# Solving pair 0 alone in PSUM, and shifting by one pair which two pairs each later solve takes

## The diff under test

The first solve takes the matrices of pair 0 alone. Their copies go into `inv_rows`, whose other 16 lanes are zeroed; one transpose makes an SBUF copy of the columns, and another puts the matrix into two PSUM banks, where the solve updates it. Every later solve n takes pairs 2n-1 and 2n, so the GpSimd solves become six, of pairs (1, 2) to (9, 10), and of pair 11 with lanes that no longer matter; the first of the six stands in the lead-in. The dummy products between the steps of the first solve are gone; the ones at the very start are twice as many with half the columns, into another bank. The lead-in is in a new order on every engine, the scaling of pair 3 moves from GpSimd to VectorE, and the first loads are issued in another order. The list below leaves out the new lead-in of ScalarE, the count of constants and the memset that zeroes `inv_rows`.

```diff
 LEAD = {
     "PE": """
-    kb.0.0 ga.0.0 ga.0.1 ga.0.2 ga.0.3 kb.0.1 ga.0.4 ga.0.5 kb.0.2 ga.1.0 ga.1.1 ga.1.2 ga.1.3 ga.1.4 vx.0.0 ga.1.5
-    kb.1.0 kb.1.1 kb.1.2 kb.2.0 ga.2.0 ga.2.1 ga.2.2 vx.0.1 ga.2.3 ga.2.4 ga.2.5 kb.2.1 ga.3.0 ga.3.1 kb.2.2 ga.3.2
-    kb.3.0 ga.3.3 ga.3.4 ga.3.5 vx.0.2 kb.3.1 t1.0.0 t1.0.1 low.0.0 t1.0.2 t2.0.0 inc.0.0 low.0.1 kb.3.2 t2.0.1
-    low.0.2 inc.0.1 t2.0.2 inc.0.2
+    kb.0.0 ga.0.0 ga.0.1 kb.0.1 ga.0.2 ga.0.3 ga.0.4 ga.0.5 kb.0.2 ga.1.0 ga.1.1 ga.1.2 ga.1.3 ga.1.4 ga.1.5 ga.2.0
+    ga.2.1 ga.2.2 ga.2.3 ga.2.4 ga.2.5 kb.1.0 kb.1.1 kb.1.2 kb.2.0 kb.2.1 kb.2.2 vx.0.0 vx.0.1 kb.3.0 kb.3.1 ga.3.0
+    vx.0.2 ga.3.1 ga.3.2 ga.3.3 t1.0.0 t1.0.1 t1.0.2 low.0.0 ga.3.4 low.0.1 t2.0.0 inc.0.0 t2.0.1 ga.3.5 inc.0.1
+    low.0.2 kb.3.2 t2.0.2 inc.0.2
     """,
     "DVE": """
-    scan.0.0 scan.0.1 decay.0.0 scale_kb.0.0 scale_a.0.0 scale_kb.0.1 scan.1.0 mask_a.0.0 scan.1.1 mask_a.0.1
+    scan.0.0 scan.0.1 decay.0.0 scale_kb.0.0 scale_a.0.0 scale_kb.0.1 scan.1.0 scan.1.1 mask_a.0.0 mask_a.0.1
     decay.1.0 mask_a.0.2 mask_a.0.3 scan.2.0 mask_a.0.4 mask_a.0.5 scan.2.1 mask_a.1.0 mask_a.1.1 decay.2.0
-    mask_a.1.2 mask_a.1.3 mask_a.1.4 scan.3.0 mask_a.1.5 scan.3.1 lab.0.0 decay.3.0 mask_a.2.0 solve.0.0 mask_a.2.1
-    solve.0.1 mask_a.2.2 solve.0.2 mask_a.2.3 solve.0.3 mask_a.2.4 solve.0.4 mask_a.2.5 solve.0.5 mask_a.3.0
-    solve.0.6 mask_a.3.1 solve.0.7 mask_a.3.2 solve.0.8 mask_a.3.3 mask_a.3.4 solve.0.9 mask_a.3.5 inv.0.0 lab.2.0
-    scan.4.0 scan.4.1 decay.4.0 next.0.0 scale_kb.4.0 next.0.1 scale_kb.4.1 scale_a.4.0 next.0.2
+    mask_a.1.2 mask_a.1.3 lab.0.0 mask_a.1.4 mask_a.1.5 solve.0.0 mask_a.2.0 mask_a.2.1 solve.0.1 mask_a.2.2
+    mask_a.2.3 mask_a.2.4 mask_a.2.5 lab.1.0 scan.3.0 solve.0.2 scan.3.1 solve.0.3 scale_kb.3.0 solve.0.4 decay.3.0
+    solve.0.5 scale_kb.3.1 solve.0.6 scale_a.3.0 solve.0.7 solve.0.8 mask_a.3.0 solve.0.9 mask_a.3.1 inv.0.0
+    scan.4.0 mask_a.3.2 scan.4.1 mask_a.3.3 decay.4.0 next.0.0 scale_a.4.0 scale_kb.4.0 next.0.1 mask_a.3.4
+    scale_kb.4.1 mask_a.3.5 next.0.2 inv.1.0
     """,
...
     "POOL": """
-    scale_kb.1.0 lab.0.0 scale_a.1.0 scale_kb.1.1 lab.0.1 lab.0.2 lab.0.3 lab.0.4 scale_kb.2.0 lab.1.0 lab.1.1
-    lab.1.2 lab.1.3 lab.1.4 scale_a.2.0 scale_kb.2.1 scale_kb.3.0 scale_a.3.0 lab.2.0 lab.2.1 lab.2.2 scale_kb.3.1
-    lab.2.3 lab.2.4 lab.3.0 lab.3.1 lab.3.2 lab.3.3 lab.3.4 solve.2.0
+    lab.0.0 scale_kb.1.0 lab.0.1 scale_a.1.0 scale_kb.1.1 lab.0.2 lab.0.3 lab.0.4 lab.1.0 scale_kb.2.0 scale_a.2.0
+    scale_kb.2.1 lab.1.1 lab.1.2 lab.1.3 lab.1.4 lab.2.0 lab.2.1 lab.2.2 lab.2.3 lab.2.4 solve.1.0 lab.3.0 lab.3.1
+    lab.3.2 lab.3.3 lab.3.4
     """,
 }
...
-EVEN, ODD = ("DVE lab", "POOL solve"), ("DVE inv",)
+ODD, EVEN = ("DVE lab", "POOL solve"), ("DVE inv",)
...
-BY_POOL = (1, 2, 3)
+BY_POOL = (1, 2)
...
-        bank = [ctx.enter_context(nc.psum_tensor(f"bank{n}", [128, 512], F32)) for n in range(8)]
-        p_b, p_ds, p_tr, p_ga, p_gr, p_y = bank[0:3], bank[3], bank[4], bank[5], bank[6], bank[7]
+        bank = [ctx.enter_context(nc.psum_tensor(f"bank{n}", [128, 512], F32)) for n in range(6)]
+        p_first = ctx.enter_context(nc.psum_tensor("p_first", [128, 1024], F32))
+        p_b, p_tr, p_ga, p_gr, p_ds, p_y = bank[0:3], bank[3], bank[4], bank[5], p_first[:, 0:512], p_first[:, 512:1024]
+
+
+
+        lab_first = p_first[:, :].rearrange("p (t s) -> p t s", t=C)
+        columns_first = sb("columns_first", [128, C, C])
+        step_first = gr_m[:, 0, :, :].rearrange("p h t -> p (h t)")
         ld_w_first = sem("ld_w_first")
...
             nh, lane = 2 * HPS[g], 16 * (k % 2) + HO[g]
             for half in range(2):
                 at = 64 * par + C * half
-                last = copy(lab_rows[at:at + C, lane:lane + nh, :],
+                last = copy((lab_rows if k else inv_rows)[at:at + C, lane:lane + nh, :],
                             ak[at:at + C, k % 4, par, HO[g]:HO[g] + nh, C * half:C * half + C])
             return last
...
                     load_kb(k + 5)
             load_w(0)
+            load_kb(0)
             load_a(0)
-            load_kb(0)
             load_w(1)
             load_kb(1)
             load_a(1)
             load_w(2)
+            load_a(2)
+            load_rm(0, 0)
             load_kb(2)
             load_w(3)
-            load_a(2)
+            load_kb(3)
             load_v(0)
-            load_kb(3)
             load_w(4)
+            load_r(1)
+            load_v(1)
             load_a(3)
-            load_rm(0, 0)
-            load_v(1)
             load_v(2)
+            load_kb(4)
             load_a(4)
-            load_kb(4)
             load_rm(0, 1)
-            load_r(1)
             for k in range(PAIRS):
                 turn(k)
             sp.wait_ge(kbt_done, 2 * PAIRS)
...
             sp.wait_ge(st_y[0], 16 * 5 * (PAIRS // 2))
             sp.wait_ge(st_y[1], 16 * 5 * (PAIRS // 2))
-        def solve_block(eng, ops, n, done, part=0, parts=1):
+        def solve_block(eng, ops, lab, columns, inv_step, n, done, part=0, parts=1):
             count = (C - 2) // parts
             at = [n * N_SOLVE + (2 * part * count + 1 if part else 0)]
             for s in range(1 + part * count, 1 + part * count + count):
                 rows, cols = C - 1 - s, s
                 outer = inv_step[:, 0:rows * cols].rearrange("p (t j) -> p t j", t=rows)
-                column = lab[:, s + 1:C, s:s + 1].broadcast_to([128, rows, cols])
+                column = columns[:, s + 1:C, s:s + 1].broadcast_to([128, rows, cols])
                 row = lab[:, s:s + 1, 0:cols].broadcast_to([128, rows, cols])
                 product = ops.tensor_tensor(outer, column, row, op=ALU.mult)
                 if s == 1:
...
-                if u == LAB_POOL[0] and k % 2 == 0 and k > 0:
-                    pool.wait_ge(labt_done, k // 2)
+                if u == LAB_POOL[0] and k % 2 and k > 1:
+                    pool.wait_ge(labt_done, k // 2 + 1)
                 copy_lab(nc.gpsimd.tensor_copy, k, u).then_inc(lab_kept_p, 1)
...
                         kept += 1
                     elif name == "solve":
-                        pool.wait_ge(labt_done, k // 2 + 1)
-                        solve_block(pool, nc.gpsimd, k // 2 - 1, solve)
+                        pool.wait_ge(labt_done, k // 2 + 2)
+                        solve_block(pool, nc.gpsimd, lab, lab, inv_step, k // 2, solve)
                     elif name == "scale_a":
                         pool.wait_ge(lab_kept_p, kept)
                         scale_a(pool, nc.gpsimd, k)
...
             def solve_first_ready(k, g):
                 n = 3 * k + g
-                if n == 0:
-                    for s in range(6, N_SOLVE, 6):
-                        pe.wait_ge(solve_0, s)
-                        keep_warm(4)
-                if g == 0 and k % 2 == 0:
-                    pe.wait_ge(invt_done, k // 2 + 1)
+                if g == 0 and (k % 2 or k == 0):
+                    pe.wait_ge(invt_done, (k + 1) // 2 + 1)
                 pe.wait_ge(b_kept, n + 1)
             def solve_first(k, g, h, par):
...
             def keep_warm(times):
                 for _ in range(times):
-                    mm(p_y[0:C, :], restart[:, 0:C], restart[:, 0:512], start=True, stop=True, skip_group_check=True)
+                    mm(bank[0][0:C, 256:512], restart[:, 0:C], restart[:, 0:256], start=True, stop=True,
+                       skip_group_check=True)
             def gram_bank_free(name, k, u):
...
                 last.then_inc(y_done, 1)
             pe.wait_ge(consts, 2)
-            keep_warm(36)
+            keep_warm(72)
...
                                         bc(later[:, :], 1, nh), op=ALU.mult).then_inc(grm_done, 1)
             def turn_lab(n):
-                dve.wait_ge(lab_kept_p, 2 * len(LAB_POOL) * (n + 1))
-                dve.wait_ge(lab_kept_a, 2 * len(LAB_ACT) * (n + 1))
-                dve.wait_ge(invt_done, n)
-                nc.vector.transpose(lab[:, :, :], lab_rows[:, :, :].rearrange("p h t -> p t h")).then_inc(labt_done, 1)
+                dve.wait_ge(lab_kept_p, len(LAB_POOL) * min(2 * n + 1, PAIRS))
+                dve.wait_ge(lab_kept_a, len(LAB_ACT) * min(2 * n + 1, PAIRS))
+                if n > 1:
+                    dve.wait_ge(invt_done, n)
+                of, rows = (lab, lab_rows) if n else (lab_first, inv_rows)
+                if n == 0:
+                    nc.vector.transpose(columns_first[:, :, :], rows[:, :, :].rearrange("p h t -> p t h"))
+                nc.vector.transpose(of[:, :, :], rows[:, :, :].rearrange("p h t -> p t h")).then_inc(labt_done, 1)
             def turn_inv(n):
                 if n > 0:
                     dve.wait_ge(solve, n * N_SOLVE)
-                    dve.wait_ge(u2_done, 6 * n)
-                nc.vector.transpose(inv_rows[:, :, :].rearrange("p h t -> p t h"), lab[:, :, :]).then_inc(invt_done, 1)
+                    dve.wait_ge(u2_done, 6 * n - 3)
```

(25 more changed lines are left out.)

## The computation

```python
def _attn_ref(r, k, v, w, a, b):
    for t in range(S):
        y[:, :, t] = einsum('bhd,bhde->bhe', rt, state)
        Sa = einsum('bhde,bhe->bhd', state, at)
        state_decay = state * wt[:, :, None, :] - einsum('bhd,bhe->bhde', Sa, bt)
        state = state_decay + einsum('bhd,bhe->bhde', vt, kt)

def _moe_ref(x, w_gate, w_val, w_out):     # 320 -> 1536 -> 320
    return (sigmoid(x @ w_gate) * (x @ w_val)) @ w_out

def _moe2_ref(x, w1, w2, w3, w_out):       # 320 -> 768 -> 320
    return max(x @ w1, x @ w2, x @ w3) @ w_out

def reference(...):
    x = _attn_ref(...) as (3072 tokens, 320)
    return _moe2_ref(_moe_ref(x))
```

## Where the time went without the edit

| | before |
|---|---|
| median of 3 executions | 1092.47 us |
| lowest, highest | 1089.70, 1094.21 us |
| time of the profiled execution | 1089.61 us |
| its span in the trace | 1087.9 us |
| mean granted clock of TensorE | 0.95 of full speed |
| TensorE busy (matmuls) | 1014.0 us, 93% |
| VectorE busy | 512.7 us, 47% |
| ScalarE busy | 418.4 us, 38% |
| GpSimd busy | 262.1 us, 24% |

### Its profile

How to read it: one execution, slowest core, us unless ns; L and a number is a source line. 1 busy time by engine, 2 the same in 40 slices (tenths; PEclk the granted TensorE clock), 3 DMA queues, 4 the chain that set the end, 5 groups by cost and what they waited for, 6 DMA issues and landing times. The chain is left out here.

```text
span 1087.9 us, 21705 instructions
## 1 busy us (share of the span) xinstructions
PE 1014.0 (93%) x8800; PEld 851.1 (78%) x8800; DVE 512.7 (47%) x789; ACT 418.4 (38%) x960; POOL 262.1 (24%) x452
## 2 busy tenths in 40 slices
PE   6657999999989986999999999999988999999998
PEld 3545888887878775888888888888867888888886
DVE  7694687877744325533233332333225443443332
ACT  3323788787866644322222222222223122111111
POOL 5648769898976000000000000000000000000000
PEclk8556899999999997999999999999998999999999
DMA  7642366665414255400003000000003000000000
GB/s 175 144 107 66 78 149 146 143 153 129 111 44 113 68 131 170 128 1 11 20 1 85 1 1 1 0 0 0 0 0 99 14 25 25 1 25 25 0 24 24
DMA packets 53248, 66.23 MB, mean 61 GB/s; under 512 B 19944, under 2 KB 40680, under 8 KB 53160
## 3 DMA queue, kind: packets, MB, share of 16 engines
q1 hardware_dynamic: 53160, 65.00, 23.3%
HBM read 57.12 MB, written 7.86 MB: 60 GB/s over the span
## 5 line engine op out<-in xcount | busy, mean ns | idle before, releaser
L1259 DVE TENSOR_TENSOR hid<-gate,gbank 128x512 f32<-128x512 f32 x72 | 49.5, 688 | 204.4 <-ACT gate L1205 204.4
L990 PE MATMUL mbank<-x_hi,w_hi 128*128 128x512 f32 x324 | 127.7, 394 | 6.7 <-DVE w_lo L1444 6.7
L1205 ACT ACTIVATE gate<-gbank 128x512 f32<-128x512 f32 x72 | 43.1, 598 | 226.7 <-PE gbank L990 226.7
L990 PE MATMUL mbank<-x_hi,w_lo 128*128 128x512 f32 x324 | 127.0, 392 | 0.0
L409 POOL TENSOR_TENSOR lab<-lab,inv_step 128x30 f32<-128x30 f32 (+9 forms) x150 | 98.5, 657 | 11.8
L401 POOL TENSOR_TENSOR inv_step<-lab 128x30 f32<-128x30 f32 (+9 forms) x150 | 92.0, 613 | 25.6 <-DVE lab L776 14.2
L1461 DVE TENSOR_TENSOR hid<-hid,mbank 128x512 f32<-128x512 f32 x72 | 49.5, 687 | 97.2 <-PE mbank L990 94.1
L990 PE MATMUL gbank<-x_hi,g_hi 128*128 128x512 f32 x216 | 84.9, 393 | 8.0 <-DVE v_lo L1239 8.0
L642 PE MATMUL bank<-a_m,lent_w 120*128 120x192 f32 (+1 forms) x288 | 65.7, 379 | 27.3 <-DVE ak L759 20.6
L990 PE MATMUL mbank<-x_lo,w_hi 128*128 128x512 f32 x216 | 85.2, 394 | 0.0
L1160 PE MATMUL gbank<-h_hi,o_hi 128*128 128x512 f32 x216 | 84.1, 390 | 1.0 <-DVE h_lo L1265 1.0
(11 more groups left out here) (136 smaller groups left out, 2091.8 us busy)
## 6 DMA issues: line engine op xcount, KB each, us to landing
lent_w<-kb_in SPq DMA_DIRECT2D x12, 720.0 KB, 6.9
r_m<-rm_in SPq DMA_DIRECT2D x24, 360.0 KB, 3.8
lent_x<-w_in SPq DMA_DIRECT2D x10, 742.5 KB, 7.0
a_t<-a_in SPq DMA_DIRECT2D x12, 360.0 KB, 4.0
r_t<-r_in SPq DMA_DIRECT2D x11, 360.0 KB, 7.3
vu_rows<-v_in SPq DMA_DIRECT2D x24, 160.0 KB, 6.8
out<-o_sb SPq DMA_DIRECT2D x6, 640.0 KB, 3.2
x<-y_t SPq DMA_DIRECT2D x48, 60.0 KB, 3.1
```

Of the source, the lines that this page charges most:

```text
L990: last = mm(out, w, x, start=n == 0, stop=n == len(seq) - 1)
L1205: nc.scalar.activation(gate[:, m % 2, :], p_gate[m % 2][:, :], ACT.Sigmoid).then_inc(gate_done, 1)
L1259: nc.vector.tensor_tensor(hid[:, m % 2, :], gate[:, m % 2, :], p_val[m % 2][:, :], op=ALU.mult).then_inc(hid_done, 1)
```

## Measured

Run time went down by 1.0%.

| | before | after |
|---|---|---|
| median | 1091.09 us (4 executions) | 1079.39 us (4 executions) |
| lowest to highest | 1088.85 to 1094.21 us | 1078.18 to 1080.27 us |
| profiled execution | 1089.61 us | 1079.31 us |
| span in the trace | 1087.9 us | 1077.6 us |
| VectorE busy, GpSimd busy | 512.7, 262.1 us | 519.3, 291.7 us |

The ratio after to before is 0.9895 (95% interval 0.9869 to 0.9920); a second measurement of the same two kernels gave 0.9899 (0.9882 to 0.9917). The kernel is faster by 11 to 12 us. The forecast, 1085 us, took 7.5 us off a median of 1092.5, so about two thirds of the gain were foreseen. The measured ratio times 1092.5 gives 1081.0 us, which lies in the stated range of 1079.5 to 1089.5 near its lower edge; the median itself, 1079.39, is 0.1 us under that edge.

What follows compares the result with a forecast made beforehand. The prediction placed the effect in the lead-in before pair 0's chain and the phase of GpSimd's solves, with later layers unchanged. A gain of 8 less about 0.5 gave 1092.5 - 7.5 = 1085 us, range 1079.5 to 1089.5.

Steps and rivals of the forecast that it cites:

- The main cause: Lead-in, TensorE's queue: without the 40 dummy products (9.85 us) pair 0's chain can start some 9.5 us sooner.
- a gain near 8: Lead-in: first inverse at 81 to 85 us, pair 0's chain at about 84 instead of 91.93.
- bad case: Lead-in: VectorE and GpSimd solves delay each other, ending at 89 and 102; turn 1 waits, giving back 6 us: 1091.
- The prediction's sum: Whole kernel: gain of 8 less about 0.5, so 1092.5 - 7.5 = 1085 us.
- perhaps 1 us: First turn: net cost of the 1.95 us transpose for GpSimd's first solve, which ends at 93 to 97.
- the same total: Steady turns: same loop in turns 1 to 8 instead of 2 to 9, solves slightly late (2.43 us wait), total unchanged.
- The clock: TensorE's granted clock: expected to rise a few us into turn 1, as before.

## Looking back

### Why the prediction was right, and what it mis-sized

- **The main cause.** 40 dummy products stood in TensorE's queue in front of the chain of pair 0 and ran for 9.85 us after its inverse was there. The prediction said that taking them out lets the chain start some 9.5 us sooner, and that is the whole result within what was measured: the kernel before with only the dummies deleted took 0.9907 of its time (0.9885 to 0.9928), the changed kernel 0.9895 and 0.9899, and the changed kernel with the dummies put back 0.9987 (0.9970 to 1.0003).
- **"The inverse at 81 to 85 us and the chain at about 84, a gain near 8."** This is the mis-sized term. The inverse was ready at 81.5 us, as forecast, and the chain began at 81.55, a gain of 10.4. The prediction counted what VectorE gets in addition (a second transpose of 1.9 us, pair 3's scaling of 2.9 us) and let parts of the solve wait for pair 2. It did not count what VectorE gets rid of. Its 60 solve instructions fell from 24.7 to 19.8 us, and its waits for Gram products between 36 and 82 us from 6.0 to 1.3 us. Still, a solve that begins 8.4 us earlier ends only 0.45 us earlier. From its first step to its last stand now also pair 3's scans and decays (6.0 us), which ran before the solve in the kernel before, pair 3's scaling, the transpose for pairs 1 and 2 (1.9 us) and waits of 3.2 us, together 8 us more than the shorter solve and less masking of Gram products give back. That the two sides come out so nearly even is luck; the prediction had weighed only one of them.
- **"VectorE and GpSimd now solve at the same time and delay each other: 1091."** The delay is real for VectorE, but with the matrix in PSUM its solve does not suffer it. With the matrix in SBUF instead, the solve took 31.0 us instead of 19.8, the inverse went back at 88.66 us (the prediction's bad case had 89) instead of 79.57, and the kernel took 1088.17 us instead of 1078.17. GpSimd's solve, which the bad case had ending at 102, did not get longer: it took 40.8 us and ended at 90.16, where it took 45.4 and ended at 96.04 with the matrix in PSUM. The prediction's sum put this delay at nothing and gave no reason, and so it was partly lucky. A hint stood in the old trace: three products of VectorE's solve lasted 1.7 to 1.9 us where their neighbours took 0.3 to 0.4, each begun within 0.2 us of a large GpSimd instruction. The Trainium skill, page "SBUF — State Buffer", section "Who interferes with whom", says that a VectorE instruction with two inputs in SBUF contends with a GpSimd instruction that reads SBUF, and one with at most one input there, outside the 2-port performance modes, does not. This case's runs agree: each of the 60 solve instructions had two SBUF inputs in the variant with 31.0 us and one in the kernel with 19.8.
- **"Starting near 50, GpSimd's solve ends at 93 to 97, and its transpose costs the first turn perhaps 1 us."** It ran from 50.67 to 96.04, and its transpose began at 98.24, 1.0 us after the first turn's start. From that start to the next 24 of the same products it was 10.0 us, and 9.0 in a second profile, against 9.4 before. A loss of 1 us is neither seen nor excluded by this. The turn itself came 15.65 us after the chain's start, and 16.42 in the second profile, against 16.79 before, which the sum did not have.
- **"In the steady turns I expect the same total."** From the first turn's start to the first layer it was 308.8 us before and 310.1 after, with three late solves in each trace (waits of up to 3.3 and 3.4 us). A second profile of the same changed kernel had 306.0, so the 1.2 us between before and after are less than one execution differs from another.
- **The clock.** That it would rise a few us into the first turn as before was right: the granted clock went from 0.50 to 1.00 6.3 us after the turn's start before, and 7.6 us after it in the changed kernel. Not foreseen was that behind the dummies the chain began at 1.00; with them deleted alone it began at 0.50, and the way from the chain to the first turn grew from 16.79 to 17.57 us. In the changed kernel, without dummies, it began at 1.00 in one profile (15.65 us to the turn) and at 0.50 in another (16.42).
- What the rest of the change adds to the deleted dummies stays open. The changed kernel was measured a second time for this: 0.990 to 0.991 was expected if the dummies are the whole gain, 0.988 to 0.989 if the rest adds something. It came out at 0.9899 (0.9882 to 0.9917), which holds both. New orders of the lead-in and of the loads were not tried by themselves.

### What to carry to other kernels

Filler work that waits on the steps of another engine is free only as long as its engine keeps up with those steps; where it arrives late, all of it runs back to back in front of the first useful instruction, so look in the timeline at what stands between a result's arrival and its first use. Before two engines are set to work side by side, look for instructions in the old trace that take several times as long as their neighbours of nearly the same shape, and at which engine began one beside them. An operand moved to PSUM can be what makes such a plan work: in the changed kernel it was worth 10 us, as much as the deletion.

### What the runs showed of the hardware

A short wait of TensorE in the steady turns can cost the clock or not, in the same kernel. Both executions of the kernel after waited 3.4 us near 268 us for a late GpSimd solve. In the first the granted clock was at half, 1.2 GHz, from about 268.6 to 275.2 us, and eight Gram products took 2.90 us; in the second it stayed at 2.4 GHz (1.00 in every stretch from 262 to 278 us), and they took 1.54 us. From the end of the wait to the same later products it was 5.99 us in the first (269.65 to 275.64) and 3.30 in the second (268.11 to 271.41), so the lower clock cost 2.7 us. TensorE's timeline and the stretches of the first (us from A to B, length, then busy us of TensorE, its weight loads, VectorE, ScalarE and GpSimd, the granted clock, DMA share and GB/s), and the timeline of the second:

```profile
269.65 2.90 PE L648 MATMUL bank<-a_m,lent_w 120*128 120x192 f32 x8 [3.43 <-DVE ak L765]
```
```profile
268.00:270.00 2.00, 0.35 (x1) 0.38 (x2) 1.97 (x3) 0.40 (x2) 1.76 (x6) 0.65 0.69 129
270.00:272.00 2.00, 2.00 (x7) 2.00 (x7) 0.56 (x1) 0.00 (x0) 1.74 (x6) 0.50 0.03 11
272.00:274.00 2.00, 2.00 (x10) 1.91 (x10) 0.56 (x1) 0.57 (x1) 1.76 (x6) 0.50 0.00 0
...
276.00:278.00 2.00, 2.00 (x55) 1.64 (x52) 1.73 (x1) 1.48 (x4) 0.00 (x0) 1.00 0.24 49
```
```profile
268.11 1.54 PE L648 MATMUL bank<-a_m,lent_w 120*128 120x192 f32 x8 [3.38 <-DVE ak L765]
```

This makes 2.7 of the 3.8 us by which the first layer starts later in the first profile than in the second (407.26 and 403.42). How much of the 7 us between the fastest and slowest execution of the kernel after (1074.23 and 1081.20) comes from such waits no trace shows. It is why differences of 1 to 2 us were taken from repeated runs here and not from one profile of each.

Where both engines solved from SBUF, the delay fell nearly all on VectorE. With the matrix of the first solve in SBUF, VectorE's products and subtractions of 240 elements took 0.67 to 0.88 us beside GpSimd's solve, and 0.39 to 0.42 with the matrix in PSUM. Of GpSimd's four steps of that size three took 0.65 to 0.73 us instead of 0.61 to 0.70; the fourth, beside a large VectorE instruction, took 1.21 and 1.24.
